# First layer's products in two banks, transposes a place later, first two steps in order, and GpSimd's tables behind VectorE's

## The chip, the cores and the metric

The kernel runs on one NeuronCore of a Trainium2 chip. The metric is device time in microseconds (us) of one execution. TensorE multiplies matrices into PSUM, an accumulator memory of eight banks (a bank holds 128 x 512 float32); VectorE and ScalarE read PSUM and work element by element; GpSimd works on SBUF, the main on-chip memory; SyncE issues DMA transfers. Engines run side by side, each through its own list of instructions in order, and wait for each other by semaphores. In the views TensorE is PE (its weight loads PEld), VectorE DVE, ScalarE ACT, GpSimd POOL, SyncE SP.

## The reference

```
# attention: 2 batches, 8 heads, 768 tokens, head size 64
scores = scale * q @ k.T - slope[h] * dist
keep   = (key < n_global) | ((rel >= 0) & (rel < n_local))
a      = softmax(where(keep, scores, -1e9));  x = (a @ v) as 1536 x 512
# first layer: w_in 512 x 2048, w_out 2048 x 512
h = x @ w_in;  g = max(h, 0) + alpha * min(h, 0);  x = g @ w_out
# second layer, other weights
h = x @ w_in2
g = (a0 + a1 h + a2 h^2 + a3 h^3) / (1 + |b0| |h| + |b1| h^2 + 1e-6)
out = g @ w_out2
```

## The kernel before

The 1536 tokens are three blocks of 512. A layer goes through the 2048 hidden columns of a block in 16 steps m of 128. Each operand is split in a high and a low part (win_hi, win_lo, xy_hi, xy_lo, g_hi, g_lo), and a product is taken three times: high by high, high by low, low by high. So the input products of a step, ps_h = w_in of m by x, are 12 instructions of 128x512 (four slices of 128 rows, kc, by three), and the output products, ps_y += w_out of m by g, are 12 as well. Both come in two halves of six.

Between them lies the gate: VectorE computes g from PSUM (`gate1`, lines 1162 and 1164), ScalarE makes g_hi (line 895), VectorE makes g_lo (line 1171). g1, the buffer of g, is single.

Attention of the first block runs at the start (functions called `first_...`, up to about 31 us). Attention of blocks 1 and 2 is laid into the first layer's work on blocks 0 and 1. It goes by doubles, d = 0 to 7 in a block: one double is two pairs of heads of 128 tokens. A double is: scores on TensorE (line 559, or 565 where a tile has no earlier keys), the distances added and the least value found on VectorE (line 1120), exponentials on ScalarE (line 870), sums, reciprocal and norm on VectorE (lines 1127, 1129, 1135, which write prob), transposes of prob on TensorE (line 579), copies of these to probT on ScalarE (line 879), and the product with the values on TensorE (line 590, "attend"), whose result ScalarE and VectorE split into xy_hi (line 888) and xy_lo (line 1143). Scores, transposes and attention results share ps_w, so a double's scores wait for the copies of the double before. ScalarE also scales the queries of the next double in place (line 829).

Where each of these stands is set by `place` and `block_events`. A block has 64 places. Places 4m and 4m+1 are ahead of the two halves of the output products of step m; 4m+2 and 4m+3 are ahead of the two halves of the input products of step m+2. VectorE's and ScalarE's lists are made from the same places: the split into g_hi and g_lo of step m+1 stands behind place 4m+1, the gate of step m+2 behind place 4m+3. Scores stand at the place `at = START + int(d * GAP)`, exponentials at `at + 1`, norm at `at + 2`, transposes at `at + 4`, attend at the scores of the next double (ahead of them); with START = 3 the scores are at places 3, 9, 16, 23, 30, 37, 43, 50, the transposes at 7, 13, 20, 27, 34, 41, 47, 54, attend at 9, 16, 23, 30, 37, 43, 50 and, for the last double, 56.

Of PSUM, ps_o is bank 0, ps_h banks 1 and 2, ps_w banks 2 and 3, ps_y banks 4 to 7; ps_low is a view of banks 0 and 1 that the attention of block 0 uses. While attention holds ps_w, the input products have bank 1 alone (`bank1` gives 0), and step c may begin when VectorE has read step c-1 (`act_ready`, c). In the third block, without attention, the steps alternate between the two banks of ps_h. The first two steps of block 0 (`first_hidden`) use banks 1 and 2; their slices come in the order (0,0), (0,1), (1,0), (0,2), (0,3), (1,1), (1,2), (1,3) of (m, kc).

On GpSimd `later_distances` (lines 1432 to 1438) makes the distance tables of the later tiles, after four of the instructions that VectorE chains for its own first table (`setup`, 4); behind it GpSimd scales the queries of the next tiles (line 1401), for which the third double's scores wait. VectorE's first table is ready with line 1068 (`dist_ready`).

Of the kernel before, what the change touches and what calls it, by code (L numbers as in the profile page):

```python
# [36 lines left out]
BLOCKS = BATCH * SEQ // TOK  # L37
STEPS = BT * PAIRS
KC = DM // P
MC = DFF // P  # L40
# [18 lines left out]
ANY_FILLS, ANY_TILE, ANY_HEAD = 6, 9, 6  # L59

AHEAD = 2, 3
START, GAP = 3, 6.8
FAR = 2.56e11
SCALE = DH ** -0.5

# [11 lines left out]
def build_program(nc, qk, vt, reach, w_in1, w_out1, alpha, w_in2, w_out2, ab, out):  # L77
    ctx = ExitStack()
    with ctx:
# [157 lines left out]
        def ps_h_at(m):  # L237

            return ps_h[:, m % 2, :] if m % 4 < 2 else (ps_s, ps_o)[m % 2][:, :]

        def bank1(attention, m):

            return 0 if attention or m >= MC else (m + 1) % 2


        n_in = sem("n_in")
# [7 lines left out]
        setup = sem("setup")  # L254
# [78 lines left out]
        def place(at, lag, what, n):  # L333
            placed.setdefault(at, []).append((n, lag, what))

        for d in range(DOUBLES):
            at = START + int(d * GAP)
            place(at - 2, -2, "scale", d)
            place(at, 0, "score", d)
            place(at + 1, 1, "exp", d)  # L340
            place(at + 2, 2, "norm", d)
            place(at + 4, 4, "turn_prob", d)
            place(START + int((d + 1) * GAP) if d < DOUBLES - 1 else at + 6, 6, "attend", d)

        def in_order(place):

# [205 lines left out]
        def _(pe):  # L552
# [91 lines left out]
            def first_hidden(m, kc):  # L644

                pe.wait_ge(x_ready, STEPS - 2 + kc // 2 * 2)
                if kc == 0:
                    pe.wait_ge(w_ready, hidden_piece(order1, m))
                    pe.wait_ge(probT_ready, STEPS - 1 + m)
                cut = slice(m * P, (m + 1) * P)  # L650
                parts = ((win_hi, xy_hi), (win_hi, xy_lo), (win_lo, xy_hi))
                for n, (w, x) in enumerate(parts):
                    mm = pe.matmul(ps_h[:, m, :], w[:, kc, cut], x[:, 0, kc, :], start=(kc == 0 and n == 0),  # L653
                                   stop=(kc == KC - 1 and n == 2))
                if kc == KC - 1:
                    mm.then_inc(h_done, 1)
# [19 lines left out]
                pe.wait_ge(x_ready, s)  # L676
                attend_double(ps_w[:, :, RESULT:], [probT[:, h, :] for h in range(2)], ab, d).then_inc(attended, 2)

            def hidden(layer, blk, m, half, order, wait_w, place, alone):

                c = MC * (blk + BLOCKS * layer) + m
                if m == 0 and layer == 0:

                    pe.wait_ge(x_ready, (blk + 1) * STEPS - 2 + 2 * half)
                if half == 0:
                    if m == 0 and layer == 1:
                        pe.wait_ge(y_read, (blk + 2) * KC)
                    if wait_w:
                        pe.wait_ge(w_ready, 2 * PIECES * layer + hidden_piece(order, m))

                    c2 = MC * blk + m
                    if layer == 1 and not (isinstance(c2, int) and c2 < 4):
                        pe.wait_ge(g2_ready, c2 - 3)
                    elif layer == 1 and c2 >= 2:
                        pass
                    elif layer == 1:
                        pe.wait_ge(act_ready, MC * BLOCKS)
                    elif not (isinstance(c, int) and c < 2):
                        pe.wait_ge(act_ready, c if alone else c - 1)
                cut = slice(m * P, (m + 1) * P)  # L700
                for kc in range(2 * half, 2 * half + 2):
                    parts = ((win_hi, xy_hi), (win_hi, xy_lo), (win_lo, xy_hi))
                    for n, (w, x) in enumerate(parts):
                        mm = pe.matmul(place, w[:, kc, cut], x[:, blk, kc, :],  # L704
                                       start=(kc == 0 and n == 0), stop=(kc == KC - 1 and n == 2))
                if half == 1:
                    mm.then_inc(h_done, 1)
# [37 lines left out]
            def run_block(layer, blk, attention, after, wait_w, wait_next):  # L745
                for what, arg in block_events(layer, attention, after):
                    if what == "h":
                        m, half = arg
                        nl, nb = (layer, blk) if m < MC else (1, 0) if after == "layer" else (layer, blk + 1)
                        place = ps_h_at(m) if nl else ps_h[:, bank1(attention, m), :]  # L750
                        hidden(nl, nb, m % MC, half, (order1, order2)[nl], wait_w if m < MC else wait_next, place, attention)
                    elif what == "y":
                        output(layer, blk, *arg, (order1, order2)[layer], wait_w, after)
                    elif what in steps:
                        steps[what](blk + 1, arg)
# [11 lines left out]
            first_turn_prob(DOUBLES - 1)  # L767
            first_attend(DOUBLES - 2)
            first_attend(DOUBLES - 1)
            for m, kc in ((0, 0), (0, 1), (1, 0), (0, 2), (0, 3), (1, 1), (1, 2), (1, 3)):  # L770
                first_hidden(m, kc)
            for blk in range(BLOCKS - 1):
                run_block(0, blk, True, "block", blk == 0, False)
            run_block(0, BLOCKS - 1, False, "layer", False, True)
# [261 lines left out]
        def _(dve):  # L1036
# [116 lines left out]
                    dve.wait_ge(y_done, MC * (BLOCKS - 1) + 2 * i + 2)  # L1153
                dve.tensor_copy(piece_views(kind, i)[0], staged(stage2, n, kind)).then_inc(w_hi_ready, 1)  # L1154

            def gate1(blk, m, place):
                c = MC * blk + m
                if not (isinstance(c, int) and c == 0):
                    dve.wait_ge(g_ready, c)
                dve.wait_ge(h_done, c + 1)  # L1160
                ph = ps_h[:, place, :]
                dve.tensor_scalar(g1[:, :], ph, 0.0, alpha_sb[:, m:m + 1], ALU.min, ALU.mult).then_inc(neg_part, 1)  # L1162
                dve.wait_ge(neg_part, c + 1)
                dve.scalar_tensor_tensor(out=g1[:, :], in0=ph, scalar=0.0, in1=g1[:, :], op0=ALU.max,  # L1164
                                         op1=ALU.add).then_inc(act_ready, 1)
# [45 lines left out]
                if (what, d) != ("norm", DOUBLES - 1):  # L1211
                    first_steps[what](d)
            dve.wait_ge(consts_in, 32)
            gate1(0, 0, 0)
            split1(0, 0)
            gate1(0, 1, 1)
            for blk in range(BLOCKS - 1):
                for what, arg in block_events(0, True, "block"):
                    if what == "g":
                        gate1(blk + arg // MC, arg % MC, bank1(True, arg))  # L1220
                    elif what == "split":
                        split1(blk + arg // MC, arg % MC)
                    elif what in steps:
                        steps[what](blk + 1, arg)
                    elif what == "end":
                        end1(blk)
            split1(BLOCKS - 1, 1)
            find_outside()
            for what, arg in block_events(0, False, "layer"):
                if what == "g" and arg < MC:  # L1230
                    gate1(BLOCKS - 1, arg, bank1(False, arg))
                elif what == "g" and arg == MC:
                    inverse2(0, 0)
                    ratio2(0, 0)
                elif what == "g" and arg == MC + 1:

                    split2(0, 0)
                elif what == "g":
                    gate2(0, arg - MC)
                elif what == "split":  # L1240
                    if arg < MC:
                        split1(BLOCKS - 1, arg)
                    if arg - AHEAD[0] < MC - 1:
                        weights(arg - AHEAD[0])
                elif what == "end":
                    end1(BLOCKS - 1)
                    inverse2(0, 1)
                    ratio2(0, 1)
# [106 lines left out]
        def _(pool):  # L1355
# [67 lines left out]

            def later_distances():

                pool.wait_ge(setup, 4)
                tail = NEAR - EDGE
                for i, (rows, at, keys_from, n) in enumerate(
                        ((slice(0, P), 0, EDGE, tail), (slice(0, P), tail + GLOB, NEAR, EDGE),
                         (slice(0, EDGE), BOTH, 0, EDGE), (slice(EDGE, P), BOTH, NEAR + EDGE, EDGE))):  # L1430
                    cut = slice(keys_from, keys_from + n)
                    pool.tensor_tensor(dist[rows, D_MID + at:D_MID + at + n], far_local[rows, cut], ahead[rows, cut],
                                       ALU.add).then_inc(later_dist_ready, 1)
                    pool.wait_ge(later_dist_ready, i + 1)
                pool.tensor_tensor(dist[:, D_MID + tail:D_MID + tail + GLOB], far_glob, nn[:, 1:2].to_broadcast([P, GLOB]),
                                   ALU.add).then_inc(later_dist_ready, 1)
                pool.wait_ge(later_dist_ready, 5)
                pool.tensor_copy(dist[:, D_MID + SLOTS:D_MID + SLOTS + BOTH], dist[:, D_MID:D_MID + BOTH]).then_inc(later_dist_ready, 1)
# [148 lines left out]
```

## Time and profile before

| | |
|---|---|
| median of 3 runs | 603.75 us (603.74 to 603.84) |
| profiled execution | 603.44 us, of which the span from first to last instruction is 601.6 us |
| TensorE busy | 587.6 us of the span (98%) |
| VectorE, ScalarE, GpSimd busy | 68%, 50%, 49% |
| chain that ended last | PE 90%, DVE 5%, issue 2%, ACT 2%, POOL 1% |
| granted TensorE clock, mean | 0.999 |

The chain that ended last is TensorE's own list nearly everywhere. A matmul of 128x512 is shown with 0.39 us, since its end is modelled, but the next one starts 0.23 us after it; idle time of TensorE is counted from the shown end.

### The profile page before, as it was taken

What the parts mean: (1) busy time and instruction counts of PE and PEld (TensorE: products, weight loads), DVE (VectorE), ACT (ScalarE), POOL (GpSimd) and SP (SyncE); (2) the same over time, 40 slices, a digit from 0 to 9 for tenths busy, and PEclk for the clock granted to TensorE, in tenths of its full rate; (3) what the DMA queues carried; (4) which work ended last, traced back from release to release, by engine and by line L of the source; (5) the groups of instructions that cost most, each with busy time, mean ns of one, the idle gap of its engine ahead of it and who ended that gap; (6) DMA issues with size and microseconds to landing.
All of it is one profiled execution on the core that took longest, in us unless ns stands there. A gap on an engine that the chain in (4) does not pass through costs nothing.

```text
span 601.6 us, 10419 instructions
## 1 busy us (share of the span) xinstructions
PE 587.6 (98%) x3831; PEld 478.1 (79%) x3831; DVE 408.7 (68%) x655; ACT 298.8 (50%) x661; POOL 292.5 (49%) x251
## 2 busy tenths in 40 slices
PE   7899999999999999999999999999999999999996
PEld 4678787878878787888888888888888888888884
DVE  6856555555654464555545699888599888599884
ACT  6823333332433343210111777666687676687662
POOL 4599671000000000034434888886488766587672
PEclk9999999999999999999999999999999999999999
DMA  8776332110211100222332100000100000100002
GB/s 274 214 265 197 122 106 80 48 48 0 94 48 47 42 27 2 70 63 80 104 104 99 43 0 1 0 2 1 71 0 0 0 0 0 70 1 1 1 0 74
DMA packets 22945, 36.08 MB, mean 60 GB/s; under 512 B 1904, under 2 KB 12144, under 8 KB 22896
## 3 DMA queue, kind: packets, MB, share of 16 engines
q1 hardware_dynamic: 22608, 35.18, 17.8%
q8 instruction: 29, 0.48, 0.3%
q10 hardware_dynamic: 288, 0.26, 0.1%
q14 instruction: 20, 0.16, 0.1%
HBM read 32.29 MB, written 3.15 MB: 59 GB/s over the span
## 4 chain that ended last, share of the span: by engine, by line
PE 90%; DVE 5%; issue 2%; ACT 2%; POOL 1%; DVEq 0%; POOLq 0%; ACTq 0%
PE ps_h L704 31%; PE ps_y L739 21%; PE ps_y L737 19%; PE ps_o L704 5%; PE ps_s L704 5%; PE ps_w L579 2%; PE ps_w L590 2%; PE ps_w L559 1%; DVE prob L1135 1%; DVE g L1162 1%; PE ps_s L610 1%; PE ps_h L653 1%; DVE ps_y L1088 1%; DVE prob L1102 1%; ACT ps_w L870 1%
## 5 line engine op out<-in xcount | busy, mean ns | idle before, releaser
L704 PE MATMUL ps_h<-xy_hi,win_hi 128*128 128x512 f32 (+1 forms) x280 | 111.2, 397 | 0.3 <-DVE g L1164 0.3
L1368 POOL TENSOR_TENSOR win_lo<-stage,win_hi 128x1024 fp32r<-128x1024 f32 x8 | 19.2, 2400 | 189.6 <-DVE win_hi L1154 189.6
L704 PE MATMUL ps_h<-xy_hi,win_lo 128*128 128x512 f32 (+1 forms) x280 | 109.2, 390 | 0.0
L704 PE MATMUL ps_h<-xy_lo,win_hi 128*128 128x512 f32 (+1 forms) x280 | 109.0, 389 | 0.0
L1375 POOL TENSOR_TENSOR denom<-denom,q_abs 128x512 f32<-128x512 f32 x48 | 62.6, 1303 | 62.7 <-ACT denom L915 62.7
L1178 DVE RECIPROCAL ps_h<-denom 128x512 f32<-128x512 f32 x24 | 80.6, 3360 | 16.8 <-POOL denom L1375 16.3
L895 ACT ACTIVATE g_hi<-g 128x512 fp32r<-128x512 f32 x48 | 30.4, 633 | 105.6 <-PE ps_y L737 62.1
L737 PE MATMUL ps_y<-g_hi,wout_hi 128*128 128x512 f32 x192 | 76.3, 397 | 0.3 <-ACT g_hi L895 0.3
L737 PE MATMUL ps_y<-g_hi,wout_lo 128*128 128x512 f32 x192 | 74.9, 390 | 0.0
L739 PE MATMUL ps_y<-wout_hi,g_hi 128*128 128x512 f32 x192 | 74.8, 390 | 0.0
L739 PE MATMUL ps_y<-wout_lo,g_hi 128*128 128x512 f32 x192 | 74.7, 389 | 0.0
L1162 DVE TENSOR_SCALAR g<-ps_h,alpha_sb 128x512 f32<-128x512 f32 x48 | 36.0, 750 | 53.9 <-PE ps_h L704 50.6
L1171 DVE TENSOR_TENSOR g_lo<-g,g_hi 128x512 fp32r<-128x512 f32 x48 | 38.2, 795 | 47.3 <-ACT g_hi L895 47.3
L1380 POOL TENSOR_TENSOR numer<-numer,p_low 128x512 f32<-128x512 f32 x48 | 62.0, 1292 | 3.8
L1377 POOL TENSOR_TENSOR numer<-numer,h_sq 128x512 f32<-128x512 f32 x48 | 62.1, 1293 | 0.0
L704 PEld LDWEIGHTS ps_h<-xy_hi,win_hi 128*128 128x128 f32 x280 | 52.6, 188 | 11.7 <-POOL win_lo L1415 0.7
L704 PEld LDWEIGHTS ps_h<-xy_hi,win_lo 128*128 128x128 f32 x280 | 52.6, 188 | 11.2
L704 PEld LDWEIGHTS ps_h<-xy_lo,win_hi 128*128 128x128 f32 x280 | 52.6, 188 | 10.3
L1178 DVE RECIPROCAL ps_s<-denom 128x512 f32<-128x512 f32 x12 | 40.3, 3360 | 17.3 <-POOL denom L1375 17.0
L739 PE MATMUL ps_y<-wout_hi,g_lo 128*128 128x512 f32 x192 | 51.8, 390 | 0.2 <-DVE g_lo L1190 0.2
L737 PE MATMUL ps_y<-g_lo,wout_hi 128*128 128x512 f32 x192 | 51.4, 390 | 0.0
L1178 DVE RECIPROCAL ps_o<-denom 128x512 f32<-128x512 f32 x12 | 40.3, 3360 | 6.0 <-POOL denom L1375 5.5
(148 smaller groups left out, 1121.4 us busy)
## 6 DMA issues: line engine op xcount, KB each, us to landing
keys<-in_qk SPq DMA_DIRECT2D x20, 360.0 KB, 3.5
vv<-in_vt SPq DMA_DIRECT2D x20, 320.0 KB, 3.5
stage<-in_w_in SPq DMA_DIRECT2D x8, 512.0 KB, 3.3
stage<-in_w_out SPq DMA_DIRECT2D x8, 512.0 KB, 3.6
out<-xy_raw SPq DMA_DIRECT2D x11, 256.0 KB, 2.2
xy_raw<-in_w_in SPq DMA_DIRECT2D x4, 512.0 KB, 5.7
xy_raw<-in_w_out SPq DMA_DIRECT2D x4, 512.0 KB, 6.5
xy_raw_lo<-in_w_in SPq DMA_DIRECT2D x4, 512.0 KB, 5.7
```

The costliest lines, as they stand in the source:

```text
L579: mm = pe.transpose(place[:, cut], prob[:, d % 2, h, cut], ident[:, :])
L704: mm = pe.matmul(place, w[:, kc, cut], x[:, blk, kc, :], start=(kc == 0 and n == 0), stop=(kc == KC - 1 and n == 2))
L737: mm = pe.matmul(ps_y[:, j, :], w[:, m, cut], g[:, m % 2, :], **flags)
L739: mm = pe.matmul(ps_y[:, j, :], g[:, m % 2, cut], w[:, m, :], **flags)
L895: act.activation(g_hi[:, m % 2, :], g1[:, :], ACT.Copy).then_inc(g_hi_ready, 1)
L1162: dve.tensor_scalar(g1[:, :], ph, 0.0, alpha_sb[:, m:m + 1], ALU.min, ALU.mult).then_inc(neg_part, 1)
L1171: dve.tensor_tensor(g_lo[:, m % 2, :], g1[:, :], g_hi[:, m % 2, :].bitcast(F32), ALU.subtract).then_inc(g_ready, 1)
L1178: dve.reciprocal(ps_h_at(m), denom[:, r, :]).then_inc(inverse_ready, 1)
L1368: pool.tensor_tensor(lo, raw, rounded, ALU.subtract).then_inc(w_ready, 1)
L1375: pool.tensor_tensor(under, under, q_abs[:, :], ALU.add).then_inc(denom_ready, 1)
L1377: pool.tensor_tensor(top, top, h_sq[:, :], ALU.mult).then_inc(numer_high, 1)
L1380: pool.tensor_tensor(top, top, p_low[:, :], ALU.add).then_inc(numer_ready, 1)
```

## The change

Input products of the first layer lie in `ps_low` throughout, step m in its bank (m + 1) % 2: bank 1 for even steps, bank 0 for odd ones. In attention blocks a step now waits for the reading of the step two before it (`act_ready`, c - 1), as it did in the third block. START is 2, and transposes and the last attend stand one place further behind their scores: scores are at 2, 8, 15, 22, 29, 36, 42, 49, transposes where they were, attend at 8, 15, 22, 29, 36, 42, 49 and 56. The first two steps go in order of m, and the wait for probT that guarded bank 2 is gone. GpSimd's tables wait for `dist_ready`.

```
-START, GAP = 3, 6.8
+START, GAP = 2, 6.8
...
-        def bank1(attention, m):
-            return 0 if attention or m >= MC else (m + 1) % 2
+        def ps_h1_at(m):
+            return ps_low[:, (m + 1) % 2, :]
...
-            place(at + 4, 4, "turn_prob", d)
-            place(START + int((d + 1) * GAP) if d < DOUBLES - 1 else at + 6, 6, "attend", d)
+            place(at + 5, 5, "turn_prob", d)
+            place(START + int((d + 1) * GAP) if d < DOUBLES - 1 else at + 7, 7, "attend", d)
...
-                    pe.wait_ge(probT_ready, STEPS - 1 + m)
...
-                        pe.wait_ge(act_ready, c if alone else c - 1)
+                        pe.wait_ge(act_ready, c - 1)
...
-            for m, kc in ((0, 0), (0, 1), (1, 0), (0, 2), (0, 3), (1, 1), (1, 2), (1, 3)):
-                first_hidden(m, kc)
+            for m in range(2):
+                for kc in range(KC):
+                    first_hidden(m, kc)
...
-                pool.wait_ge(setup, 4)
+                pool.wait_ge(dist_ready, 1)
```

TensorE, block 0, from the last output products of step 0 to the input products of step 2, before: the scores of double 0 (line 559) stand between the halves of the input products (line 704).

```order
L737 MATMUL ps_y<-g_lo,wout_hi 128x512 x4
L704 MATMUL ps_h<-xy_hi,win_hi 128x512
L704 MATMUL ps_h<-xy_lo,win_hi 128x512
L704 MATMUL ps_h<-xy_hi,win_lo 128x512
L704 MATMUL ps_h<-xy_hi,win_hi 128x512
L704 MATMUL ps_h<-xy_lo,win_hi 128x512
L704 MATMUL ps_h<-xy_hi,win_lo 128x512
L559 MATMUL ps_w<-keys 64x168 x2
```

The same stretch now:

```order
L736 MATMUL ps_y<-g_lo,wout_hi 128x512 x4
L559 MATMUL ps_w<-keys 64x168 x2
L559 MATMUL ps_w<-keys 64x104
L559 MATMUL ps_w<-keys 64x64 x2
L559 MATMUL ps_w<-keys 64x104
L559 MATMUL ps_w<-keys 64x168 x2
L559 MATMUL ps_w<-keys 64x104
L559 MATMUL ps_w<-keys 64x64 x2
L559 MATMUL ps_w<-keys 64x104
L703 MATMUL ps_low<-xy_hi,win_hi 128x512
```

The scores moved ahead of all twelve input products of the step, and these write ps_low.

ScalarE, block 0, from the copies of double 0's transposes (probT) to those of double 1, before:

```order
L879 ACTIVATE probT<-ps_w 128x384 x2
L829 ACTIVATE keys<-keys,qscale 128x128 x2
L888 ACTIVATE xy_hi<-ps_w 128x2x128
L895 ACTIVATE g_hi<-g 128x512
L870 ACTIVATE ps_w,rowsum<-ps_w,negmax 128x168 x4
L879 ACTIVATE probT<-ps_w 128x384 x2
```

The same stretch now:

```order
L829 ACTIVATE keys<-keys,qscale 128x128 x2
L879 ACTIVATE probT<-ps_w 128x384 x2
L888 ACTIVATE xy_hi<-ps_w 128x2x128
L870 ACTIVATE ps_w,rowsum<-ps_w,negmax 128x168 x4
L895 ACTIVATE g_hi<-g 128x512
L879 ACTIVATE probT<-ps_w 128x384 x2
```

The scaling of the next queries went ahead of the copies, and the exponentials of double 1 ahead of g_hi of step 3. The same holds at double 5.

VectorE, block 0, around the scores of double 2 (xy_lo is the result of double 1, ISA with negmax the first of the distances of double 2), before:

```order
L1162 TENSOR_SCALAR g<-ps_h,alpha_sb 128x512
L1164 SCALAR_TENSOR_TENSOR g<-ps_h,g 128x512
L1171 TENSOR_TENSOR g_lo<-g,g_hi 128x512
L1162 TENSOR_SCALAR g<-ps_h,alpha_sb 128x512
L1164 SCALAR_TENSOR_TENSOR g<-ps_h,g 128x512
L1143 TENSOR_TENSOR xy_lo<-ps_w,xy_hi 128x2x128
L1120 ISA ps_w,negmax<-dist,ps_w 128x168
```

The same stretch now:

```order
L1162 TENSOR_SCALAR g<-ps_low,alpha_sb 128x512
L1164 SCALAR_TENSOR_TENSOR g<-ps_low,g 128x512
L1171 TENSOR_TENSOR g_lo<-g,g_hi 128x512
L1143 TENSOR_TENSOR xy_lo<-ps_w,xy_hi 128x2x128
L1120 ISA ps_w,negmax<-dist,ps_w 128x168
```

The gate of step 5, which stood ahead of double 2's distances, stands behind them. GpSimd's and SyncE's lists keep their order.

## Rows read from the trace of the kernel before

**Rows 1.** Waits of PE: us in total, times, longest.
```profile
PE ps_w L579 <- DVE prob L1135: 1.6, 5, 0.4
...
PE ps_h L704 <- DVE g L1164: 0.3, 1, 0.3
PE ps_y L737 <- ACT g_hi L895: 0.3, 1, 0.3
```

**Rows 2.** Windows: stretch, then busy us of each engine, clock, DMA.
```profile
139.50:247.38 107.88, 106.92 (x945) 86.92 (x944) 57.56 (x156) 39.30 (x124) 0.00 (x0) 1.00 0.13 42
247.38:345.00 97.62, 97.62 (x432) 80.88 (x431) 54.22 (x81) 23.12 (x40) 42.92 (x21) 1.00 0.25 80
345.00:595.00 250.00, 249.79 (x1102) 206.23 (x1101) 212.53 (x141) 174.59 (x283) 181.40 (x145) 1.00 0.02 9
```

**Rows 3.** Timeline of PE, steps 0 to 2: start us, us, idle before.
```profile
36.62 0.39 PE L653 MATMUL ps_h<-xy_hi,win_lo 128*128 128x512 f32 x1
37.28 0.50 PE L737 MATMUL ps_y<-g_hi,wout_hi 128*128 128x512 f32 x1 [0.27 <-ACT g_hi L895]
...
40.58 0.47 PE L704 MATMUL ps_h<-xy_hi,win_hi 128*128 128x512 f32 x1 [0.29 <-DVE g L1164]
```

**Rows 4.** Timeline of DVE and ACT there.
```profile
31.46 0.42 DVE L1109 TENSOR_TENSOR xy_lo<-ps_y,xy_hi 128x256 fp32r<-128x256 f32 x1 [0.26 <-ACT xy_hi L855]
35.08 0.75 DVE L1162 TENSOR_SCALAR g<-ps_h,alpha_sb 128x512 f32<-128x512 f32 x1 [3.19 <-PE ps_h L653]
35.87 0.69 DVE L1164 SCALAR_TENSOR_TENSOR g<-ps_h,g 128x512 f32<-128x512 f32 x1
...
36.59 0.63 ACT L895 ACTIVATE g_hi<-g 128x512 fp32r<-128x512 f32 x1 [5.23 <-DVE g L1164]
```

**Rows 5.** Timeline of PE at transposes of doubles 0, 2 and 4.
```profile
48.28 0.40 PE L704 MATMUL ps_h<-xy_hi,win_lo 128*128 128x512 f32 x1
48.52 0.82 PE L579 MATMUL ps_w<-ident,prob 128*128 128x128 f32 x6
49.09 0.48 PE L704 MATMUL ps_h<-xy_hi,win_hi 128*128 128x512 f32 x1
...
71.44 0.87 PE L579 MATMUL ps_w<-ident,prob 128*128 128x128 f32 x6 [0.39 <-DVE prob L1135]
...
94.41 1.07 PE L737 MATMUL ps_y<-g_lo,wout_hi 128*128 128x512 f32 x4
95.59 0.66 PE L579 MATMUL ps_w<-ident,prob 128*128 128x128 f32 x4
```

**Rows 6.** Timeline of ACT and DVE ahead of double 2's transposes.
```profile
68.58 0.64 ACT L895 ACTIVATE g_hi<-g 128x512 fp32r<-128x512 f32 x1
...
69.33 0.69 DVE L1171 TENSOR_TENSOR g_lo<-g,g_hi 128x512 fp32r<-128x512 f32 x1 [1.72 <-ACT g_hi L895]
```

**Rows 7.** Lines by shape, DVE, 36 to 66 us, then 139 to 250 us.
```profile
L1171 DVE TENSOR_TENSOR g_lo<-g,g_hi 128x512 fp32r<-128x512 f32 x5 | 7.4, 1478 | 2.8 <-ACT g_hi L895 2.8
...
L1171 DVE TENSOR_TENSOR g_lo<-g,g_hi 128x512 fp32r<-128x512 f32 x17 | 11.7, 689 | 11.0 <-ACT g_hi L895 11.0
```

**Rows 8.** Timeline of ACT at double 0's copies.
```profile
49.10 0.87 ACT L879 ACTIVATE probT<-ps_w 128x384 f32<-128x384 f32 x2 [2.23 <-PE ps_w L579]
```

**Rows 9.** Timeline of the start: DVE, POOL, PE.
```profile
6.17 0.36 DVE L1068 SCALAR_TENSOR_TENSOR dist<-xy_raw_lo,nn 128x8 bf16<-128x8 f32 x1
...
6.82 0.30 DVE L1088 CUSTOM_DVE_ANT_0 ps_y<-dist,ps_y 128x128 f32<-128x128 bf16 x1 [0.29 <-PE ps_y L565]
...
5.84 1.46 POOL L1432 TENSOR_TENSOR dist<-xy_raw_lo 128x32 bf16<-128x32 f32 x4 [3.26 <-DVE xy_raw_lo L1065]
...
7.87 1.18 POOL L1401 TENSOR_TENSOR keys<-keys,qscale 128x256 f32<-128x256 f32 x2
...
9.08 0.82 PE L559 MATMUL ps_y<-keys 64*64 64x168 f32 x24 [0.74 <-POOL keys L1401]
10.25 0.30 PE L579 MATMUL ps_w<-ident,prob 128*128 128x128 f32 x1 [0.35 <-DVE prob L1102]
```

More of the change, by code:

```diff
@@ L652, in first_hidden @@
                 for n, (w, x) in enumerate(parts):
-                    mm = pe.matmul(ps_h[:, m, :], w[:, kc, cut], x[:, 0, kc, :], start=(kc == 0 and n == 0),
+                    mm = pe.matmul(ps_h1_at(m), w[:, kc, cut], x[:, 0, kc, :], start=(kc == 0 and n == 0),
                                    stop=(kc == KC - 1 and n == 2))
@@ L677, in attend, with hidden @@
                 attend_double(ps_w[:, :, RESULT:], [probT[:, h, :] for h in range(2)], ab, d).then_inc(attended, 2)
-            def hidden(layer, blk, m, half, order, wait_w, place, alone):
+            def hidden(layer, blk, m, half, order, wait_w, place):
                 c = MC * (blk + BLOCKS * layer) + m
@@ L749, in run_block @@
                         nl, nb = (layer, blk) if m < MC else (1, 0) if after == "layer" else (layer, blk + 1)
-                        place = ps_h_at(m) if nl else ps_h[:, bank1(attention, m), :]
-                        hidden(nl, nb, m % MC, half, (order1, order2)[nl], wait_w if m < MC else wait_next, place, attention)
+                        place = ps_h_at(m) if nl else ps_h1_at(m)
+                        hidden(nl, nb, m % MC, half, (order1, order2)[nl], wait_w if m < MC else wait_next, place)
                     elif what == "y":
@@ L1154, in weights, with gate1 @@
                 dve.tensor_copy(piece_views(kind, i)[0], staged(stage2, n, kind)).then_inc(w_hi_ready, 1)
-            def gate1(blk, m, place):
+            def gate1(blk, m):
                 c = MC * blk + m
@@ L1160, in gate1 @@
                 dve.wait_ge(h_done, c + 1)
-                ph = ps_h[:, place, :]
+                ph = ps_h1_at(m)
                 dve.tensor_scalar(g1[:, :], ph, 0.0, alpha_sb[:, m:m + 1], ALU.min, ALU.mult).then_inc(neg_part, 1)
@@ L1213, in _ @@
             dve.wait_ge(consts_in, 32)
-            gate1(0, 0, 0)
+            gate1(0, 0)
             split1(0, 0)
-            gate1(0, 1, 1)
+            gate1(0, 1)
             for blk in range(BLOCKS - 1):
@@ L1219, in _ @@
                     if what == "g":
-                        gate1(blk + arg // MC, arg % MC, bank1(True, arg))
+                        gate1(blk + arg // MC, arg % MC)
                     elif what == "split":
@@ L1230, in _ @@
                 if what == "g" and arg < MC:
-                    gate1(BLOCKS - 1, arg, bank1(False, arg))
+                    gate1(BLOCKS - 1, arg)
                 elif what == "g" and arg == MC:
```

## The prediction

> **What bounds the kernel now.** I read the waits of TensorE first, then the windows, then the timeline at each wait, and asked of every one whether the change moves what ends it. TensorE sets the time: from 247 to 345 us it is busy for 97.62 of 97.62 us, from 345 to 595 us for 249.79 of 250.00, at a granted clock of 1.00 throughout [rows 2]. There 432 products of 128x512 take 97.62 us, 0.226 us each, so a half step of six is 1.36 us and a step 2.72. Whatever TensorE gains ahead of 247 us is therefore kept, if nothing later runs by a clock of its own. In the block from 139.5 to 247.4 us it is idle for 0.96 us. The waits that this change could touch are few: transposes that wait for prob (line 579, 1.6 us in five waits), and at the first steps one wait for g_hi and one for the gate [rows 1].
>
> The view understates them, since a product is shown with 0.39 us while its successor normally starts 0.23 after it (0.24 for a transpose: 48.28 to 48.52 [rows 5]). So a row that says idle 0.39 started 0.54 later than it would have without the wait; to every idle belong another 0.15 or 0.16. And the first instruction behind a wait is longer, by 0.05 for transposes (0.87 against 0.82 for the six [rows 5]) and by 0.11 and 0.08 for products (0.50 and 0.47 against 0.39 [rows 3]).
>
> **First two steps in order.** Step 0 now ends behind 12 products instead of 15, three by 0.23 = 0.69 us sooner. VectorE was idle there for 3.19 us until TensorE was done [rows 4], so the gate of step 0 goes from 35.08 to 34.39, and g_hi, which ended at 36.59 + 0.63 = 37.22, ends at 36.53. TensorE's 24 products end their issue at 36.62 + 0.23 = 36.85 [rows 3], so g_hi is ready 0.3 ahead and the wait at 37.28 goes: 0.27 + 0.16 + 0.11 = 0.54 us. What could be late instead is x: the seventh product now needs the last xy_lo. It issues 17 products ahead of the one at 36.62, at 32.7; xy_lo ends at 31.46 + 0.42 = 31.88 [rows 4]. No wait.
>
> **Two banks.** The wait at 40.58 is for the gate of step 1, which shared the one bank; now step 2 needs the gate of step 0 alone, done at 35.87 + 0.69 - 0.69 = 35.87. It goes: 0.29 + 0.16 + 0.08 = 0.53 us [rows 3, 4]. In the rest of the attention blocks no input product waits for a gate: there is one such wait in all [rows 1], so there two banks bring nothing by themselves; they free VectorE to do distances ahead of a gate, below. Products that alternate between two banks cost the same: the third block does so at 0.226 us each [rows 2]. The scores of double 0 may now go ahead of step 2, since no gate reads ps_w's banks.
>
> **Transposes a place later.** Six transposes wait for prob: in both attention blocks those of doubles 2 (idle 0.39 in the first [rows 5]), 4 (idle 0.11 in the first: 94.41 + 1.07 to 95.59 [rows 5]) and 7. The view counts five with 1.6 us and leaves the small one out [rows 1]. Lateness: 1.6 + 0.11 idle, six times 0.15, six times 0.05: 1.71 + 0.90 + 0.30 = 2.91 us.
>
> Whether a place is enough I read from where scores stand in a step, that is their place modulo 4, since this sets which gate and which split lie between the distances and prob on VectorE. Before, remainder 0 (double 2) was late by 0.54 at four places; remainder 2 (doubles 4 and 7) by less; remainders 3 and 1 (doubles 0, 3, 6 and 1, 5) did not wait. Now the remainders are 2, 0, 3, 2, 1, 0, 2, 1 for doubles 0 to 7, at five places. A place is 1.36 us: remainder 0 has 1.36 - 0.54 = 0.82 to spare, the others more. All six waits go: 2.91 us. Two places have less room than that:
> - Double 0 of block 0: TensorE comes 1.07 us sooner, VectorE's chain behind the gate of step 0 only 0.69. Its transposes started without a wait at 48.52 [rows 5], and their place in the list is unchanged. At worst, had there been no slack, they wait 0.38; at best nothing. I take 0.
> - Doubles 1 and 5 get the order that double 2 had: exponentials ahead of g_hi on ScalarE, hence g_hi and g_lo ahead of the norm [rows 6]. There g_lo took 0.69; while GpSimd is at work it takes 1.48 in the mean against 0.69 without [rows 7]. That is 0.79 more against 0.82 to spare, at double 1 of block 0. I take 0.05.
>
> The Trainium skill, "SBUF — State Buffer", section "Who interferes with whom", says that a VectorE instruction with two SBUF inputs, as g_lo is, and a GpSimd instruction that reads SBUF exclude each other for a whole instruction. The trace agrees in kind (1.48 against 0.69); by the rule the delay can be all of a GpSimd product, and the wait at double 1 would then be longer than my 0.05, which is the second rival.
>
> Attend, at doubles 0 and 5, is now one place behind the transposes instead of two. The copies run from 49.10 to 49.97 [rows 8]; six products from 49.09 [rows 5] end their issue at 49.09 + 1.36 + 0.1 = 50.55. 0.5 us is left, and the scaling of queries that ScalarE did behind the copies is now ahead of them, in its idle 2.23 us [rows 8]. Cost 0; without that cover each would cost up to the copies' 0.87.
>
> **GpSimd's tables.** They started at 5.84, beside VectorE's first table, and now start behind it, 6.17 + 0.36 = 6.53 plus the 0.16 that a semaphore took there: 0.85 us later. A gain is excluded, since VectorE waited 0.29 for TensorE behind its table [rows 9]. What is late next is the scaled queries, 7.87 + 0.6 = 8.47, now 9.3, for which the scores at 9.08 wait; behind these the transposes at 10.25 had 0.35 idle for prob. So 9.08 becomes at most 9.4 and the 0.35 hide it. Bounds: 0 and 0.85; I take 0.05, near the first.
>
> **Sum.** 0.54 + 0.53 + 2.91 = 3.98, less 0.05 and 0.05: 3.9 us (0.65%). The profiled execution has 603.44 us, so 599.5; the median of the runs lies 0.31 above that execution, so I predict 599.8.
>
> **The rivals.**
> - New waits at doubles 1 and 5. For: the order there is the one that waited before. Against: a place more. Four places in two blocks, at 0.1 to 0.4 each, chiefly in block 0 where GpSimd runs: 600.2 to 601.2.
> - The tables cost. For: a view gives GpSimd as the releaser at 9.08. If the 0.85 goes through undiminished: 600.6.
> - Prob is held by VectorE's queue and not by distance, so that the six waits stay and the first steps alone gain 1.07: 602.7, the same within 0.2%. Against: VectorE waits for TensorE or ScalarE in that stretch (1.72 us idle ahead of g_lo [rows 6]).
> - Slower: attend waits for probT at doubles 0 and 5, and so do the next scores. It decides once copies start over 0.5 us later than now, and to undo 3.9 us the four must cost 1 us each, so start 1.5 us later: as if ScalarE did a set of four exponentials first. Then 604 to 606. Against: nothing of that kind stands ahead of them in its list.
>
> **How the numbers follow.** Forecast 0.72 (599.3 to 600.2); new waits 0.10; tables 0.07; queue 0.07; slower 0.04. A measurement of this kernel can tell about 0.2%, 1.2 us, from no change. Faster: 0.72 + 0.10 + 0.07 = 0.89; same 0.07; slower 0.04. The range from 599.1 to 601.2 holds the first three cases.
>
> **What would show it.** After the change the waits have no row of line 579 for line 1135 and none of a product for g_hi or a gate ahead of 247 us; output products of step 0 start near 36.85, the third block of the first layer begins about 3.9 us sooner. A row of line 590 that waits for probT would speak for the last rival; scores of the third double at 9.4 with transposes past 10.3 for the tables. It is wrong if line 579 still waits, or if the lead at 247 us is lost later.

## The result and the profile after

The changed kernel took 599.89 us (median of four runs, 599.47 to 600.79) against 603.80 us for the kernel before (603.74 to 604.09): a ratio of 0.9936, with a 95% interval from 0.9919 to 0.9954, 3.9 us less. The profiled execution has 599.47 us with a span of 597.6.

The page of the changed kernel first, the busy line and the shares of the chain that ended last:

```profile
PE 585.2 (98%) x3831; PEld 478.6 (80%) x3831; DVE 407.4 (68%) x655; ACT 299.0 (50%) x661; POOL 292.4 (49%) x251
...
PE 94%; DVE 2%; ACT 1%; issue 1%; DMA 1%; POOL 1%; POOLq 0%; DVEq 0%; ACTq 0%
```

TensorE has as much of the span as before, and more of the chain. VectorE had 5% and ScalarE 2% of it before; of that, 17.2 us and 5.6 us lay between the first input product and 247 us, in the attention blocks, and there nothing of either is left. The waits of TensorE, in the columns of [rows 1]; these are the largest and the last of the list:

```profile
PE ps_w L579 <- DVE prob L1102: 1.7, 3, 1.0
...
PE ps_y L738 <- DVE g_lo L1190: 0.2, 1, 0.2
```

All three rows of [rows 1] are gone, and none has come in their place: what is left belongs to the start, to the attention of the first block (up to the first input product at 31.26) and to the seam of the layers. The windows, in the columns of [rows 2], moved by the 4.3 us that the blocks are ahead:

```profile
135.21:243.08 107.87, 107.87 (x952) 88.50 (x952) 57.71 (x156) 39.25 (x124) 0.00 (x0) 1.00 0.13 42
243.08:340.00 96.92, 96.92 (x429) 80.30 (x428) 53.52 (x81) 22.43 (x39) 42.28 (x21) 1.00 0.24 81
```

The first of them, idle for 0.96 us before, is now busy for 107.87 of 107.87 us. In the other, the third block, nothing has changed, and 0.226 us for a product stands (96.92 / 429). The timeline of TensorE around steps 0 to 2, which answers to [rows 3]:

```profile
36.61 0.39 PE L652 MATMUL ps_low<-xy_hi,win_lo 128*128 128x512 f32 x1
36.83 0.39 PE L736 MATMUL ps_y<-g_hi,wout_hi 128*128 128x512 f32 x1
...
38.65 1.07 PE L736 MATMUL ps_y<-g_lo,wout_hi 128*128 128x512 f32 x4
39.64 0.82 PE L559 MATMUL ps_w<-keys 64*64 64x168 f32 x24
40.40 0.50 PE L703 MATMUL ps_low<-xy_hi,win_hi 128*128 128x512 f32 x1
```

The first output product of step 0 starts 0.22 behind its predecessor, and no row has a wait. VectorE, ScalarE and GpSimd in the same stretch:

```profile
34.38 0.75 DVE L1162 TENSOR_SCALAR g<-ps_low,alpha_sb 128x512 f32<-128x512 f32 x1 [2.49 <-PE ps_low L652]
...
36.63 0.92 DVE L1171 TENSOR_TENSOR g_lo<-g,g_hi 128x512 fp32r<-128x512 f32 x1 [0.77 <-ACT g_hi L895]
37.59 0.75 DVE L1162 TENSOR_SCALAR g<-ps_low,alpha_sb 128x512 f32<-128x512 f32 x1
...
35.90 0.64 ACT L895 ACTIVATE g_hi<-g 128x512 fp32r<-128x512 f32 x1 [4.53 <-DVE g L1164]
...
35.97 1.05 POOL L1407 CAST win_hi<-xy_raw 128x1024 fp32r<-128x1024 f32 x1
37.09 2.86 POOL L1415 TENSOR_TENSOR win_lo<-xy_raw,win_hi 128x512 fp32r<-128x512 f32 x2
```

The same place in the kernel before, three rows that [rows 4] did not need:

```profile
37.33 1.60 DVE L1171 TENSOR_TENSOR g_lo<-g,g_hi 128x512 fp32r<-128x512 f32 x1 [0.77 <-ACT g_hi L895]
38.96 0.75 DVE L1162 TENSOR_SCALAR g<-ps_h,alpha_sb 128x512 f32<-128x512 f32 x1
...
37.09 2.98 POOL L1415 TENSOR_TENSOR win_lo<-xy_raw,win_hi 128x512 fp32r<-128x512 f32 x2
```

The gate of step 0 starts at 34.38 and g_hi ends at 36.54 (34.39 and 36.53 in the prediction). The gate of step 1 came 1.37 us earlier (38.96 to 37.59), not 0.69: g_lo of step 0 used to start 0.24 behind GpSimd's subtraction at 37.09, the first of two, which took 1.29, and took 1.60 itself; now it starts ahead of that, with 0.39 left of the cast at 35.97, and takes 0.92. In both cases it ends about 0.55 behind the GpSimd instruction that was running when it started (38.38 to 38.93, 37.02 to 37.55). The transposes of doubles 0 and 2, with the product ahead of each, against [rows 5]:

```profile
47.10 0.40 PE L703 MATMUL ps_low<-xy_hi,win_lo 128*128 128x512 f32 x1
47.34 0.82 PE L579 MATMUL ps_w<-ident,prob 128*128 128x128 f32 x6
...
69.48 0.40 PE L703 MATMUL ps_low<-xy_hi,win_lo 128*128 128x512 f32 x1
69.72 0.82 PE L579 MATMUL ps_w<-ident,prob 128*128 128x128 f32 x6
```

Each starts 0.24 behind its predecessor, and the transposes of the other 14 doubles start 0.23 to 0.24 behind theirs. The copies of double 0 on ScalarE ([rows 8]), and g_lo on VectorE ([rows 6, 7]) at double 1, the tightest place:

```profile
47.92 0.87 ACT L879 ACTIVATE probT<-ps_w 128x384 f32<-128x384 f32 x2 [1.61 <-PE ps_w L579]
...
54.92 1.22 DVE L1171 TENSOR_TENSOR g_lo<-g,g_hi 128x512 fp32r<-128x512 f32 x1 [1.72 <-ACT g_hi L895]
```

And the start of the program, against [rows 9]:

```profile
5.88 0.23 DVE L1068 SCALAR_TENSOR_TENSOR dist<-xy_raw_lo,nn 128x8 bf16<-128x8 f32 x1
6.83 0.29 DVE L1088 CUSTOM_DVE_ANT_0 ps_y<-dist,ps_y 128x128 f32<-128x128 bf16 x1 [0.72 <-PE ps_y L565]
...
6.26 1.44 POOL L1432 TENSOR_TENSOR dist<-xy_raw_lo 128x32 bf16<-128x32 f32 x4 [3.68 <-DVE dist L1068]
8.28 1.18 POOL L1401 TENSOR_TENSOR keys<-keys,qscale 128x256 f32<-128x256 f32 x2
...
9.08 0.82 PE L559 MATMUL ps_y<-keys 64*64 64x168 f32 x24 [0.56 <-ACT prob L840]
10.25 0.41 PE L579 MATMUL ps_w<-ident,prob 128*128 128x128 f32 x2 [0.35 <-DVE prob L1102]
```

GpSimd's tables start 0.42 later, VectorE's first use of its own table is where it was (6.83 against 6.82), and scores and transposes start at 9.08 and 10.25 as before. So this part showed neither gain nor cost.

### The profile page after: what moved, and what is told of

Same layout as the page of the kernel before. It is cut to its first block, busy times and chain, and to the rows that moved or that the text cites. A ratio compares the mean times of both kernels' runs of the same rounds, so it can differ in the third digit from the quotient of the medians.

```text
span 597.6 us, 10419 instructions
## 1 busy us (share of the span) xinstructions
PE 585.2 (98%) x3831; PEld 478.6 (80%) x3831; DVE 407.4 (68%) x655; ACT 299.0 (50%) x661; POOL 292.4 (49%) x251
## 4 chain that ended last, share of the span: by engine, by line
PE 94%; DVE 2%; ACT 1%; issue 1%; DMA 1%; POOL 1%; POOLq 0%; DVEq 0%; ACTq 0%
PE ps_y L736 22%; PE ps_low L703 21%; PE ps_y L738 21%; PE ps_h L703 11%; PE ps_o L703 5%; PE ps_s L703 5%; PE ps_w L590 2%; PE ps_w L579 2%; PE ps_w L559 1%; PE ps_low L652 1%; DMA keys<-in_qk 1%; DVE ps_y L1088 1%; DVE prob L1102 1%; ACT prob L840 0%; PE ps_low L590 0%
## 5 line engine op out<-in xcount | busy, mean ns | idle before, releaser
L703 PE MATMUL ps_low<-xy_hi,win_hi 128*128 128x512 f32 x184 | 73.5, 400 | 0.0
L1162 DVE TENSOR_SCALAR g<-ps_low,alpha_sb 128x512 f32<-128x512 f32 x48 | 36.0, 750 | 54.9 <-PE ps_low L703 52.4
L703 PE MATMUL ps_low<-xy_hi,win_lo 128*128 128x512 f32 x184 | 71.8, 390 | 0.0
L703 PE MATMUL ps_low<-xy_lo,win_hi 128*128 128x512 f32 x184 | 71.6, 389 | 0.0
L1171 DVE TENSOR_TENSOR g_lo<-g,g_hi 128x512 fp32r<-128x512 f32 x48 | 36.6, 762 | 50.1 <-ACT g_hi L895 50.1
L738 PEld LDWEIGHTS ps_y<-wout_hi,g_lo 128*128 128x128 f32 x192 | 36.0, 188 | 8.0 <-DVE g_lo L1190 0.6
L738 PEld LDWEIGHTS ps_y<-wout_hi,g_hi 128*128 128x128 f32 x192 | 36.0, 188 | 7.9 <-ACT g_hi L929 0.5
L736 PEld LDWEIGHTS ps_y<-g_hi,wout_hi 128*128 128x128 f32 x192 | 36.0, 188 | 7.9
```

Source lines behind the costliest of these rows:

```text
L703: mm = pe.matmul(place, w[:, kc, cut], x[:, blk, kc, :], start=(kc == 0 and n == 0), stop=(kc == KC - 1 and n == 2))
L736: mm = pe.matmul(ps_y[:, j, :], w[:, m, cut], g[:, m % 2, :], **flags)
L738: mm = pe.matmul(ps_y[:, j, :], g[:, m % 2, cut], w[:, m, :], **flags)
L1171: dve.tensor_tensor(g_lo[:, m % 2, :], g1[:, :], g_hi[:, m % 2, :].bitcast(F32), ALU.subtract).then_inc(g_ready, 1)
```

## The experiments

All kernels compute the whole result. The first input product starts at 30.8 to 31.6 us in all profiles but one, and between 30.81 and 33.18 in three profiles of one and the same kernel (e1_order, e1_again, e1_third). So the gain is counted on TensorE from that product to the one that stands at 250.10 us in the kernel before (218.84 us there). From that product to the last one every kernel took 346.01 to 346.05 us, so the lead is kept whole. Ratios are to runs of the kernel before made beside each kernel. The last column is what follows the start of the last product, to the end of the span.

| kernel | us, median | ratio to before (95%) | gain up to the third block | first product at | tail |
|---|---|---|---|---|---|
| before | 603.80 | 1 | 0 | 31.26 | 5.51 |
| changed | 599.89 | 0.9936 (0.9919 to 0.9954) | 4.30 | 31.26 | 5.81 |
| e1_order | 602.78 | 0.9985 (0.9976 to 0.9994) | 1.10 | 33.18 | 5.63 |
| e2_banks | 603.32 | 0.9996 (0.9987 to 1.0005) | 0.59 | 30.89 | 6.13 |
| e3_later | 600.61 | 0.9949 (0.9935 to 0.9962) | 3.11 | 31.64 | 5.55 |
| e4_no_tables | 599.30 | 0.9930 (0.9916 to 0.9943) | 4.25 | 31.10 | 5.76 |
| e5_four | 605.42 | 1.0033 (1.0020 to 1.0046) | -2.13 | 30.93 | 5.61 |
| e6_start3 | 599.98 | 0.9940 (0.9926 to 0.9955) | 4.25 | 30.84 | 5.94 |
| e1_again | 601.99, one run | | 1.18 | 30.81 | 5.64 |
| e1_third | 602.29, one run | | 1.13 | 30.94 | 5.87 |
| e7_order_later | 599.62 | 0.9925 (0.9911 to 0.9939) | 4.28 | 31.63 | 5.69 |
| before_again | 603.43, one run | | 0.05 | 31.16 | 5.73 |

**e1_order: the order of m alone.** On the kernel before:

```diff
-            for m, kc in ((0, 0), (0, 1), (1, 0), (0, 2), (0, 3), (1, 1), (1, 2), (1, 3)):
-                first_hidden(m, kc)
+            for m in range(2):
+                for kc in range(KC):
+                    first_hidden(m, kc)
```

> The kernel before with the first two steps in order of m and nothing else. My theory: the wait of the output products of step 0 for g_hi goes (0.5 us), but step 2 still needs the gate of step 1 in the one bank, and that gate moves by 0.69 us only, so about 0.3 us of wait stays at step 2: TensorE's lead over the kernel before at 250 us is 0.7 us, 603.1 us, transposes wait as before. Rival (both waits have one cause, the late end of step 0): lead 1.1 us. Second rival (VectorE's chain swallows it at the next transposes): lead 0.

It gained 1.10 us, the wait for g_hi and the wait for the gate both; the number is the first rival's and not the theory's 0.7. The second of these waits was to be the banks' part.

**e2_banks: the two banks alone.** The changed kernel with the rest as before:

```diff
-START, GAP = 2, 6.8
+START, GAP = 3, 6.8
...
-            place(at + 5, 5, "turn_prob", d)
+            place(at + 4, 4, "turn_prob", d)
...
-                pool.wait_ge(dist_ready, 1)
+                pool.wait_ge(setup, 4)
```

(the last attend at `at + 6`, and the first two steps in the old order)

> The changed kernel with START 3, the transposes at four places and attend as before, the first steps in the old order and GpSimd's tables as before: two banks alone. My theory: step 2 no longer waits for the gate of step 1, the wait of step 0's output products stays, the six waits of transposes stay: lead 0.5 us at 250 us, 603.3 us. Rival (two banks free VectorE throughout the attention blocks and shorten the transposes' waits): lead 1.5 us or more. Rival (nothing without the order): lead 0.

It gained 0.59. Its waits of TensorE have these two rows and none for a gate:

```profile
PE ps_w L579 <- DVE prob L1134: 1.6, 5, 0.4
...
PE ps_y L736 <- ACT g_hi L894: 0.3, 1, 0.3
```

So banks alone remove the gate's wait, and nothing at the transposes, where the 1.6 us in five waits of [rows 1] stand unchanged.

**e3_later: the place alone**, on the kernel before, with one bank and START 3:

```diff
-            place(at + 4, 4, "turn_prob", d)
-            place(START + int((d + 1) * GAP) if d < DOUBLES - 1 else at + 6, 6, "attend", d)
+            place(at + 5, 5, "turn_prob", d)
+            place(START + int((d + 1) * GAP) if d < DOUBLES - 1 else at + 7, 7, "attend", d)
```

> The kernel before with transposes five places behind their scores and the last attend seven, START still 3, one bank, old order of the first steps: the place alone. My theory: all six waits of transposes for prob go, the two waits at the first steps stay: lead 3.1 us at 250 us, 600.7 us. Rival (with one bank VectorE must do the gate first, so some waits stay): lead 1 to 2 us. Rival (attend, now one place behind the transposes at doubles 0 and 5, or step 0 of the next block, waits instead): rows of line 590 waiting for probT and a lead under 2.5 us.

It gained 3.11. Its waits keep the two of the first steps and have no row of line 579 for line 1135:

```profile
PE ps_h L704 <- DVE g L1164: 0.3, 1, 0.3
...
PE ps_y L737 <- ACT g_hi L895: 0.3, 1, 0.3
```

**e4_no_tables: the changed kernel with GpSimd's tables as before.**

```diff
-                pool.wait_ge(dist_ready, 1)
+                pool.wait_ge(setup, 4)
```

> The changed kernel with GpSimd's tables started as before, beside VectorE's first table. My theory: the edit is worth nothing, since VectorE's first table ends well ahead of the scores it waits for in either order: input products begin at 31.26 us in both and the lead is 4.3 us, time as the changed kernel within 0.3 us. Rival (the two engines hold each other up, and the order saves start time): products begin 0.2 us or more later than in the changed kernel.

4.25 against 4.30, as far apart as two profiles of the kernel before (0.05, below): the tables' new place can't be seen in the time.

**e5_four: the changed kernel with transposes at four places.**

```diff
-            place(at + 5, 5, "turn_prob", d)
+            place(at + 4, 4, "turn_prob", d)
```

(and the last attend at `at + 6`)

> The changed kernel with transposes four places behind their scores again and the last attend six (START 2, two banks, order of m, tables as changed). My theory, from the place of the scores modulo 4: doubles 1 and 5 (remainder 0) and 3 and 6 (remainder 2) now wait for prob, double 0 does not (no result of a double before it is split ahead of its distances), doubles 2, 4 and 7 do not: 0.53 for remainder 2, 0.60 for remainder 0, more at double 1 of block 0 where GpSimd is at work. Together about 5 us: lead at 250 us -0.5 to -1.0 us, so about 604.5 us, slower than the kernel before. Rival (four places cost the six waits of before whatever the order): lead 1.2 us, 602.8 us. Rival (two banks make a place superfluous): lead 4.3 us, 599.9 us.

Its lead is -2.13 us where -0.5 to -1.0 was expected: TensorE comes later to the third block than in the kernel before. Its waits of TensorE, and the transposes of doubles 0 and 1 of the first block, then of the second:

```profile
PE ps_w L579 <- DVE prob L1135: 4.1, 10, 1.0
...
46.46 0.77 PE L579 MATMUL ps_w<-ident,prob 128*128 128x128 f32 x5 [0.66 <-DVE prob L1135]
...
58.20 0.87 PE L579 MATMUL ps_w<-ident,prob 128*128 128x128 f32 x6 [1.00 <-DVE prob L1135]
...
155.16 0.88 PE L579 MATMUL ps_w<-ident,prob 128*128 128x128 f32 x6 [0.28 <-DVE prob L1135]
...
166.30 0.88 PE L579 MATMUL ps_w<-ident,prob 128*128 128x128 f32 x6 [0.39 <-DVE prob L1135]
```

And on GpSimd and VectorE: the cast and g_lo ahead of the transposes of double 1 in the first block, g_lo there in the second, and, for double 0 of the first block, the reciprocal ahead of its prob:

```profile
55.20 1.04 POOL L1407 CAST wout_hi<-xy_raw 128x1024 fp32r<-128x1024 f32 x1
...
55.48 1.30 DVE L1171 TENSOR_TENSOR g_lo<-g,g_hi 128x512 fp32r<-128x512 f32 x1 [1.72 <-ACT g_hi L895]
...
164.19 0.69 DVE L1171 TENSOR_TENSOR g_lo<-g,g_hi 128x512 fp32r<-128x512 f32 x1 [1.71 <-ACT g_hi L895]
...
45.21 0.18 DVE L1129 RECIPROCAL rden<-den 128x4 f32<-128x4 f32 x1 [0.47 <-DVE den L1127]
```

With START 2 the doubles' remainders (the place of their scores modulo 4) are those of the changed kernel, and at four places the lateness shows itself (idle plus 0.15):

| double | 0 | 1 | 2 | 3 | 4 | 5 | 6 | 7 |
|---|---|---|---|---|---|---|---|---|
| remainder | 2 | 0 | 3 | 2 | 1 | 0 | 2 | 1 |
| block 0, us late | 0.80 | 1.15 | 0 | 0.43 | 0 | 0.33 | 0.43 | 0 |
| block 1, us late | 0.43 | 0.54 | 0 | 0.43 | 0 | 0.55 | 0.43 | 0 |

Remainders 1 and 3 do not wait, 2 and 0 do. In block 1, where no GpSimd runs, the sizes are 0.43 and 0.54. In block 0 double 1 is later by 0.61, which is what g_lo takes longer there (1.30 against 0.69): the cast had 0.76 us to go when g_lo started, and g_lo ended 0.54 behind it. Double 0 was expected not to wait and is 0.80 and 0.43 late: that part of the expectation fell, and with the restarts these two waits are the 1.4 us that the ten waits cost beyond the expected 5. The trace shows where the 0.37 between the two blocks arise: at double 0 of block 0, the first to run these lines, rden (line 1129) starts 0.47 behind the end of den (line 1127), at the other 15 doubles 0.10. It is so in all twelve profiles; the reason isn't known.

**e6_start3: the changed kernel with START 3.**

```diff
-START, GAP = 2, 6.8
+START, GAP = 3, 6.8
```

> The changed kernel with START 3: scores at their old places, everything that follows them one place later than in the changed kernel, so transposes at 8, 14, 21, 28, 35, 42, 48, 55. My theory: five places are enough at every remainder, the start of the scores does not matter: lead 4.3 us at 250 us, 599.9 us. Rival (scores a place sooner are part of the gain, or the last attend at 57 makes step 0 of the next block wait for x): lead under 3.8 us, with a wait of an input product for xy_lo near 140 and 245 us.

4.25, no transpose late. Of the two starts, 2 and 3, neither is better at five places.

**e1_again and e1_third: e1_order, profiled twice more.** In e1_order the input products began 1.9 us later than elsewhere (33.18), so that VectorE met GpSimd's work at another moment.

> The first steps in order of m alone, the same kernel as e1_order, for the step that its run left open: there g_lo of step 0 took 1.12 us, not the 1.60 of the kernel before, as input products began 1.9 us later beside another GpSimd product, and no wait stayed. My theory: the wait of step 2 for the gate of step 1 follows g_lo of step 0: about 0.3 us of it stays where g_lo takes 1.6, none where it takes 1.3 or less; counted from the first input product the gain is 0.7 us in the one case and 1.1 in the other. Rival (the wait goes whatever g_lo takes): 1.1 us.

> Once more the same kernel, for another arrival of the first loads: gain 0.7 us from the first input product if g_lo of step 0 takes about 1.6 us, 1.1 us if 1.3 or less. Rival: 1.1 us either way.

Both began near 31 us and gained 1.18 and 1.13. VectorE, GpSimd and TensorE in e1_again, where step 2's first product still needs the gate of step 1:

```profile
36.19 0.92 DVE L1172 TENSOR_TENSOR g_lo<-g,g_hi 128x512 fp32r<-128x512 f32 x1 [0.77 <-ACT g_hi L896]
37.15 0.75 DVE L1163 TENSOR_SCALAR g<-ps_h,alpha_sb 128x512 f32<-128x512 f32 x1
37.93 0.69 DVE L1165 SCALAR_TENSOR_TENSOR g<-ps_h,g 128x512 f32<-128x512 f32 x1
...
36.65 2.87 POOL L1416 TENSOR_TENSOR win_lo<-xy_raw,win_hi 128x512 fp32r<-128x512 f32 x2
...
38.20 1.07 PE L737 MATMUL ps_y<-g_lo,wout_hi 128*128 128x512 f32 x4
39.10 0.39 PE L704 MATMUL ps_h<-xy_hi,win_hi 128*128 128x512 f32 x1
```

The gate ends at 37.93 + 0.69 = 38.62, half a microsecond ahead of the product at 39.10, which does not wait, with one bank. What was expected for a g_lo of 1.6 us stays untried: with the new order it took 0.92, 0.92 and, in e1_order, 1.12. Had it taken 0.68 more, the gate would have ended near 39.3 and the product been late; that is an estimate.

**e7_order_later: order and place on the kernel before**, so one bank, START 3 and the tables as they were: the diffs of e1_order and e3_later together.

> The kernel before with the first steps in order of m and transposes five places behind their scores, one bank and START 3: what two banks and the tables add to the two other parts. My theory: the transposes give 3.1 us, the order 0.7 to 1.1 by g_lo of step 0, so 3.8 to 4.2 us from the first input product, 599.6 to 600.0 us: two banks are worth 0.1 to 0.5 us. Rival (with one bank a gate holds up the later transposes or an input product in the attention blocks): under 3.5 us.

4.28 against 4.30 for the changed kernel, and 599.62 us. Its waits have no row of line 579 for prob's last instruction, none for g_hi and none for a gate. e6_start3 has the two banks and the changed tables besides, and gained 4.25. Two edits do what four did.

**before_again: the kernel before, profiled a second time.**

> The kernel before, unchanged, for the spread of the start and of the end between executions: input products began between 30.8 and 33.2 us in the kernels so far, which my theory puts to the arrival of the first loads and not to any edit; so it may begin anywhere from 30.8 to 33, with the same waits behind the first product as before. Rival (the edits set the start): 31.3 us again.

A gain of 0.05; the three profiles of e1_order's kernel lie 0.08 apart (1.10 to 1.18). So much at least is the spread of the measure. The first input product came at 31.16, near the 31.26 of the first profile, which does not tell the theory from the rival.

## Why the prediction was right, and which step of it was not

**The sum.** The prediction has 3.9 us and 599.5 for a profiled execution; TensorE is 4.30 ahead, the end 0.3 less, 4.0. The 0.3 are the tail: from the start of the last output product to the end of the span 5.81 us instead of 5.51. Over all kernels the tail is 5.5 to 6.1, and 5.51 to 5.73 for the kernel before alone, so this is put to the run and not to the change. It was not part of the sum. The terms that were named came to 1.15 + 3.12 = 4.27 where the sum had 3.98, less 0.10 for costs that did not show; that the time still agrees with the forecast to 0.1 us is luck in its last tenths.

**TensorE sets the end, and its lead is kept.** Shown: 346.0 us from the third block to the last product in all twelve profiles, with leads from -2.13 to 4.30.

**First two steps in order 0.54, two banks 0.53.** Measured together 0.58 + 0.57 = 1.15, the two waits that were named. The attribution is the step that failed. The banks remove the gate's wait only while the old order stands (e2_banks, 0.59). The order removes both (1.10, 1.18, 1.13), and with it in place the banks bring nothing (e7_order_later without them, 4.28; e6_start3 with them, 4.25). The working moved the gate of step 1 along with that of step 0, by 0.69, and took the duration of g_lo between them as given. It came 1.37 earlier, as g_lo fell from 1.60 to 0.92: it now starts with 0.39 left of GpSimd's cast, where it had started with 1.05 left of a subtraction. [Rows 7] had shown that g_lo's time depends on GpSimd; the prediction used that for double 1, where it might cost, and not here, where it gave.

**Transposes a place later, 2.91.** Measured 0.60 + 0.33 + 0.53 in block 0 and 0.60 + 0.53 + 0.53 in block 1, 3.12, and 3.11 alone in e3_later. The lateness was right (2.64 read from the starts of the transposes and of the products ahead of them, against 2.61 from idle plus 0.15); the restart behind each of the six waits was taken as 0.05 and is 0.08 in the mean. That the number of places decides, and the remainder by how much, is shown by e5_four; ten waits there cost 4.30 + 2.13 = 6.43 us, of which 5.52 is lateness and the rest, at 0.08 to 0.09 each, the restarts. The prediction had put remainder 2 below 0.54, and it is 0.43 for full doubles.

**Doubles 0, 1 and 5, less 0.05.** No wait came. In e5_four double 1 was late by 1.15 us at four places, of the 1.36 that the fifth gives, so about 0.21 was to spare where the prediction had 0.03; double 0 had 0.56. The rival of new waits (the first of its list, though the prediction also calls it the second) had its narrowest place there, and did not come about. On the rule of the Trainium skill ("SBUF — State Buffer", section "Who interferes with whom"), that a VectorE instruction with two SBUF inputs and a GpSimd instruction that reads SBUF exclude each other for a whole instruction: the traces agree, and give the sizes. In block 0 of the twelve profiles 72 g_lo started with more than 0.15 us left of a running GpSimd instruction, and each ended 0.54 to 0.55 us behind the end of that instruction, with 0.71 to 1.78 us in all. A GpSimd instruction that starts behind g_lo does not lengthen it: in e2_banks g_lo at 60.14 took 0.69, and the cast that started 0.08 behind it took 1.52 instead of 1.04. So the delay is what is left of one GpSimd instruction; at double 1 in e5_four that made 0.61.

**Tables, 0.05.** Cost nothing that can be seen. The size of the move was wrong: 0.42 us later and not 0.85, since VectorE's table ended 0.42 earlier (6.11 against 6.53). Of this, 0.23 is an earlier start of its chain, behind a load (line 1064 at 4.98 against 5.21); the rest is shorter instructions, 0.06 at line 1067 and 0.13 at line 1068, which took 0.23 instead of 0.36, and 0.36 again in e4_no_tables, where GpSimd's tables run beside it. The prediction also misread what releases the scores at 9.08. They need one scaled query, ready at 8.47 before and 8.89 after, and the fourth exponential (line 840), which ends at 9.02 before and at 9.03 after. From the kernel before:

```profile
8.81 0.21 ACT L840 ACTIVATION_READ_ACCUMULATOR prob<-ps_y,negmax 128x1 f32 x1
```

GpSimd's 0.42 were hidden there, behind ScalarE, and not at 10.25, where the prediction had seen the cover; the view of the kernel before names GpSimd, whose second scaling ends at 9.05.

**Attend, and the slower rival.** The copies began at 47.92 with 1.61 us idle ahead of them, and no row of line 590 waits for probT. The rival that VectorE's queue holds prob falls with e3_later: there the place alone removed all six waits.

## What to carry to other kernels

An engine that is 98% busy and waits in small pieces can be predicted by going from wait to wait: idle time, the 0.15 that the view hides behind the shown length of a product, and the slower restart. Here that gave 3.98 us for the waits, which brought 4.27. When one edit moves the start of an instruction whose time depends on what another engine does beside it, work out its new duration as well as its new start; here g_lo's 0.68 us made a second edit superfluous. Before a bank or a buffer is spent on a wait, try whether the cheaper edit ahead of it has already removed that wait.

## What the runs showed of the hardware that was not expected

In e1_order the granted clock of TensorE fell ahead of the input products. Two of its rows, where it waits for vv and, 5 us later, for prob:

```profile
24.04 0.91 PE L590 MATMUL ps_low<-probT,vv 56*64 56x128 f32 x40 [1.36 <-DMA vv<-in_vt]
...
29.14 1.46 PE L579 MATMUL ps_w<-ident,prob 128*128 128x128 f32 x6 [0.97 <-DVE prob L1103]
```

The windows behind that, in the columns of [rows 2]; the last but two is the granted clock:

```profile
28.00:29.00 1.00, 0.17 (x2) 0.00 (x0) 0.77 (x4) 0.96 (x3) 0.00 (x0) 1.00 0.49 95
29.00:30.00 1.00, 0.86 (x5) 0.86 (x6) 0.83 (x3) 0.00 (x0) 0.43 (x1) 0.63 0.97 361
30.00:31.00 1.00, 1.00 (x11) 0.67 (x13) 0.00 (x0) 0.85 (x2) 0.92 (x2) 0.50 1.00 368
...
33.00:34.00 1.00, 0.93 (x12) 0.69 (x5) 0.39 (x2) 0.39 (x1) 1.00 (x2) 1.00 0.98 344
```

Behind these waits the clock goes from 1.00 to 0.50, from 2.4 to 1.2 GHz, and is back at 1.00 from 33 on; from 30 to 33 TensorE was busy throughout. At the lower level six transposes took 1.46 us, where six at 27.30 had taken 0.87. The wait for vv and this clock are a part of why the first input product is at 33.18 there and near 31 in e1_again, whose code is the same. The start also moves by 0.8 us (30.8 to 31.6) at a granted clock of 1.00; what moves it was not found. So kernels that differ by less than a microsecond are told apart by the stretch from the first input product, and not by their spans.
